# ScalarE copies V's sink columns before, and no longer behind, its rounding of q

**Trace summary.** The page is one execution under the profiler, slowest core; times in us unless marked ns, Lnnn a source line. Parts: engine busy times, 40 slices in busy tenths (PEclk is TensorE's granted clock), DMA queues, the critical chain, the costliest instruction groups (busy, mean ns, idle before and its releaser), DMA issues.

```text
span 1084.2 us, 18550 instructions
## 1 busy us (share of the span) xinstructions
PE 1068.6 (99%) x5797; PEld 918.6 (85%) x5798; DVE 442.5 (41%) x1139; ACT 414.0 (38%) x874; POOL 332.5 (31%) x413
## 2 busy tenths in 40 slices
PE   9999999999999999999999999999999999999998
PEld 9999999988788888888888888888888888888887
DVE  6677767786222252222473333223223323222222
ACT  5887889843222242222362222222222222222222
POOL 8988889954365222112020010001001001000000
PEclk9999999999999999999999999999999999999999
DMA  9987888244711142121230000001001101000001
GB/s 233 219 201 178 209 232 224 88 174 134 270 39 48 43 160 77 48 78 46 100 136 21 20 30 29 19 0 48 19 10 39 29 10 39 0 0 10 30 1 39
DMA packets 59186, 90.22 MB, mean 83 GB/s; under 512 B 7936, under 2 KB 32512, under 8 KB 59136
## 3 DMA queue, kind: packets, MB, share of 16 engines
q1 hardware_dynamic: 53376, 70.72, 23.6%
q0 software_dynamic: 5760, 18.89, 5.1%
HBM read 70.18 MB, written 19.41 MB: 83 GB/s over the span
## 4 chain that ended last, share of the span: by engine, by line
PE 92%; ACT 2%; DMA 2%; DVE 2%; issue 2%; POOL 1%; POOLq 0%; ACTq 0%; DVEq 0%
PE psum L1323 8%; PE psum L1325 8%; PE psum L1324 8%; PE psum L1316 8%; PE psum L1314 8%; PE psum L1315 8%; PE psum L1022 5%; PE psum L1254 4%; PE psum L1260 4%; PE psum L1257 4%; PE psum L1223 4%; PE psum L1227 4%; PE psum L1231 4%; PE psum L997 3%; PE psum L983 2%; PE psum L984 2%
## 5 line engine op out<-in xcount | busy, mean ns | idle before, releaser
L2144 DVE TENSOR_TENSOR g<-psum,g 128x512 f32<-128x512 f32 x96 | 66.3, 692 | 292.2 <-ACT g L1577 292.2
L1577 ACT ACTIVATE g<-psum 128x512 f32<-128x512 f32 x96 | 57.4, 599 | 305.3 <-PE psum L1316 304.5
L1323 PE MATMUL psum<-w_hi,gT_hi 128*128 128x512 f32 x384 | 151.4, 394 | 0.0
L1325 PE MATMUL psum<-w_hi,gT_lo 128*128 128x512 f32 x384 | 149.7, 390 | 0.0
L1324 PE MATMUL psum<-w_lo,gT_hi 128*128 128x512 f32 x384 | 149.6, 390 | 0.0
L1314 PE MATMUL psum<-x2T,win_hi 128*128 (+1 forms) x384 | 149.6, 390 | 0.0
L1316 PE MATMUL psum<-x2T,win_lo 128*128 (+1 forms) x384 | 149.6, 389 | 0.0
L1315 PE MATMUL psum<-x2T,win_hi 128*128 (+1 forms) x384 | 149.5, 389 | 0.0
L952 POOL DMA_INDIRECT out<-o_out,out_rows x20 | 21.5, 1075 | 409.0 <-ACT o_out L1597 404.5
L1022 PE MATMUL psum<-v_sb,pT 128*128 128x74 f32 x704 | 101.4, 263 | 0.6 <-DVE pT L1863 0.6
L1850 DVE CUSTOM_DVE_ANT_0 s_msk<-psum,mask_sb 128x260 f32<-128x260 f32 (+1 forms) x192 | 76.3, 403 | 54.6 <-PE psum L984 29.8
(11 more groups left out here) (315 smaller groups left out, 1905.3 us busy)
## 6 DMA issues: line engine op xcount, KB each, us to landing
qk_raw<-qkT SPq DMA_DIRECT2D x32, 390.0 KB, 5.9
stage<-w SPq DMA_DIRECT2D x12, 1024.0 KB, 7.7
qk_raw<-qkT SPq DMA_DIRECT2D x32, 198.0 KB, 6.5
x<-y_rows SPq DMA_DIRECT2D x24, 256.5 KB, 2.7
vT_sb<-vT SPq DMA_DIRECT2D x16, 384.0 KB, 5.9
v_sb<-vP SPq DMA_DIRECT2D x16, 384.0 KB, 6.2
x_rows<-x_sb SPq DMA_DIRECT2D x16, 384.0 KB, 3.4
win_raw<-w SPq DMA_DIRECT2D x16, 256.0 KB, 3.9
```

The lines of the kernel that those rows point to most:

```text
L1323: pe.matmul(psum[:, OB[t], :], gh, hi, start=(f == 0), stop=False)
L1325: return pe.matmul(psum[:, OB[t], :], gT_lo[:, f % 4, t * P:(t + 1) * P], hi, start=False, stop=(f == F2C - 1))
L2144: dve.tensor_tensor(g32[:, f % 2, :], psum[:, FB[f % 2], :], g32[:, f % 2, :], ALU.mult)\
```

**Starting point.**

| what | value |
| --- | --- |
| median of three runs | 1085.51 us (1084.75 to 1085.57) |
| the profiled execution's own time | 1086.0 us |
| its span in the profile | 1084.2 us |
| PE busy | 1068.6 us (99%) |
| DVE busy | 442.5 us (41%) |
| ACT busy | 414.0 us (38%) |
| POOL busy | 332.5 us (31%) |
| attention | about the first 219 us of the span |
| granted clock of PE | 1.0 of full over the whole span |

**Task.**

```python
scores = scale * np.matmul(q, k.transpose(0, 1, 3, 2))
keep = is_sink | in_window             # is_sink: key < 4; in_window: 0 <= query - key < 128
scores = np.where(keep, scores, -1e9)
a = softmax(scores)
attn = np.matmul(a, v)                 # (4, 8, 768, 64)
x = attn.transpose(0, 2, 1, 3).reshape(3072, 512)
x = moe(x)                             # top-1 of 8 experts: relu(x @ w1[e]) @ w2[e], times the gate
h = x @ w_in
out = (h * sigmoid(1.702 * h)) @ w_out
```

**Modification.** In the step in which both are issued, ACT now does the copy of the sink columns first and the rounding of q second. The shared semaphore therefore counts them in the other order, and the two numbers waited for are changed to fit: PE's is met by the copy of its pair, POOL's by the rounding behind it. No instruction is added or taken away.

```diff
     def spread_count(g):
 
-        return g + 1 + len([k for k in range(g + 1) if rounds_q(k)])
+        return g + 1 + len([k for k in range(g) if rounds_q(k)])
...
                 if by_act:
                     low_k()
                     pool.wait_ge(qk_split, g * 2 - 1)
-                    pool.wait_ge(q_rounded_sinks_spread, spread_count(g // 2) - 1)
+                    pool.wait_ge(q_rounded_sinks_spread, spread_count(g // 2) + 1)
                     low_q()
...
                 g = ahead(b * HT + n, 0)
                 if n < HT and g is not None:
+                    spread_sinks(g)
                     if rounds_q(g):
                         round_q(2 * g)
-                    spread_sinks(g)
```

**Estimate beforehand.** PE was taken to bound the kernel, in the attention too. 1085.5 less 5.6 us of waits gives 1079.9; with a few tenths set against it, the forecast was 1080.2 us, range 1079.2 to 1082.8.

**Outcome.** Run time stayed within half a per cent, down by 0.3%.

| | before | changed |
| --- | --- | --- |
| median of eleven runs | 1085.57 us | 1081.92 us |
| span of the profiled execution | 1084.2 us | 1079.9 us |
| that execution's own time | 1086.0 us | 1081.62 us |

The ratio is 0.997, with a 95% interval of 0.9958 to 0.9982: 3.65 us by the medians. In a later comparison the same two kernels gave 0.9968.

What follows compares the result with a forecast made beforehand.

Steps and rivals of the forecast that it cites:

- The wait would go in all eleven pairs: Attention, PE ahead of the sink columns' product: all eleven waits for ScalarE's copy go, 0.5 us each, 5.6 us in all.
- ScalarE's loss of slack would cost nothing: ScalarE's copy and rounding: rounding ends some 0.3 us later, but ScalarE idles 0.49 us behind the pair, so PE loses nothing.
- A few tenths would be lost, as GpSimd would lose its lead rather than stop PE: Attention: GpSimd, busy 12.43 to 12.61 of 13 us, loses its lead of some microseconds over PE; a few tenths lost.
- a shortage at the splits of q and k at the start of a head: Start of a head: with too little GpSimd lead, part of the gain returns as a wait for the split, about 1082.
- "About 1082" if GpSimd had too little room: Total time in us if part of the gain comes back as a wait for the split at a head's start.
- The rival, that the later rounding of q would delay GpSimd and so PE: GpSimd's low part of q: 0.3 us later per pair, PE waits 11 times 0.5 us, 1085.5 us; within 0.2%: chance 0.12.

**Why the prediction held, and where its sum was off.**

The kernel became faster because PE (TensorE) no longer waits for ScalarE's copy of the sink columns: eleven waits of 0.5 us, 5.6 us in all, fell to none. It became faster by only 3.65 us (1085.57 to 1081.92 us) because PE now reaches one later place, the ranking of the first three batches' tokens, before GpSimd has the running counts for it. It idles 2.4 us there and then runs some 3 us at half the clock, which costs 1.4 us more on the next few steps. With the counts made earlier, wait and half clock are gone and the changed kernel takes 1079.49 us.

- **The wait would go in all eleven pairs: right.** The copy is over at 179.04 us in the changed kernel while PE is still at the products ahead of it, and the product that waited follows without a gap. PE gained more than that on its way to the ranking, 7.1 us. Some 1.4 us of the rest are smaller waits that shrank in this pair of traces: 0.5 us at the gates' products, 0.6 at a ranking in the second batch, 0.3 for ScalarE's exponentials. The second goes with the change, as it is 1.2 us in all three profiles with the old order and 0.6 in all five with the new one; the other two appear with either order, and are not ascribed to it.
- **ScalarE's loss of slack would cost nothing: right.** ScalarE is busy 12.28 of 13 us in place of 11.64, and no wait of PE for it is left in the attention.
- **A few tenths would be lost, as GpSimd would lose its lead rather than stop PE: this step failed.** The term was set at 0.3 us. GpSimd could follow PE by 4.35 us and no further. Its gain came where it had waited for others: for ScalarE's rounding (7.0 us in all, then 4.1) and once for VectorE (2.3 us, then 0.4). In the kernel before, the last of these waits stood at 160 us; from there on GpSimd was busy up to 12.6 of 13 us in both kernels and ran at its own pace, 4.4 us ahead of where it had been, while PE went on gaining. Its reserve at the ranking was 0.39 us. The prediction looked for a shortage at the splits of q and k at the start of a head. That place too was reached: at the last head the split was ready 2.6 us ahead of its use before the change and just in time after it, but the wait in that profile was only 0.2 us. The 2.4 us came at the running counts, which the prediction did not look at.
- **"About 1082" if GpSimd had too little room: the number came true, and by luck.** The forecast gave this figure for a wait at the splits. The measured 1081.92 us has another place, the ranking, and contains a fall of the clock, for which the forecast had no term.
- **The wait at the ranking is what kept the gain small.** With GpSimd's counts made 2.25 us earlier in the changed kernel, the wait and the half clock vanished, and the ratio to the kernel before was 0.9936 in place of 0.9968, or 3.5 us; the medians themselves, 1079.49 and 1081.9 us, lie 2.4 us apart. So the price at the end is known as 2.4 to 3.5 us, less than the 3.8 that wait and half clock add up to in the trace. The same edit in the kernel before gave 0.9997. With the ranking two steps later the ratio was 0.9937 (median 1080.01 us), and 0.9994 in the kernel before. With the new order in only seven pairs of eleven it was 0.9953, no slower than with eleven: the last four exchanges deepened the wait and showed no gain.
- **The rival, that the later rounding of q would delay GpSimd and so PE: not what happened.** GpSimd's waits for the rounding fell from 7.0 to 4.1 us. ScalarE comes to the rounding itself earlier: in the pair looked at it started at 178.95 us in place of 184.97, 6.0 us earlier, more than GpSimd's 4.4.

The clock is the part that no wait list shows. The Trainium skill, "TensorE: Matmul & The Clock Gate", section "What's actually happening", says that a gate sets the clock of the array by how busy it has lately been, at full or at half rate. The trace agrees: 1.00 up to the wait, 0.50 just behind it, then back. What this costs the changed kernel as a whole is not shown. Three of its eighteen executions (eleven at first, seven later) had a mean granted clock of 1.0, and so no such stretch, and took 1081.63 to 1081.92 us, no less than those at 0.998, whose median was 1081.6.

Behind the ranking some of the loss came back in the profiled executions: the turning of the first open rows stands 3.2 us earlier and the end 4.3 us, because a wait of 0.6 us for VectorE's copy and 0.5 of 0.9 us of a wait for gathered rows are gone. The first goes with the wait at the ranking: 0.4 to 0.7 us of it stand in each of the five profiles in which PE waited at most 0.3 us there, and none in the three in which it waited longer. The second ranges from nothing to 1.5 us over the profiles, and stays open.

A second way in which the change can save time was not tried. In the old order the wait for the copy was itself twice followed by half the clock, in the profile of the kernel before with the counts made earlier. Beside the experiments the kernel before ran 34 times, and 20 of these executions had a mean granted clock under 1.0; with the counts earlier, or with seven pairs exchanged, none of ten had. How much of the 3.65 us comes from this is open.

**What to carry to other kernels.**

When a wait goes away, add up how much earlier the bounding engine arrives at every later meeting point, and compare it with the reserve of each partner there; a partner that is busy 97% of the stretch, as GpSimd was here, cannot follow, and look at its rare products too: here the shortage came at counts that are made once. Where the reserve is used up, further gains upstream show nothing at the end until that product is made earlier or used later: here either edit brought 1.9 to 2.4 us by the medians, or 3.4 to 3.5 by the ratios, on top of the change, and nothing without it. The Trainium skill, "Perfetto Trace Analysis", section "Optimization Strategies", advises to speed up the engines that block the critical path; these runs agree, and show that the blocking engine can change when one wait is gone.

**What the hardware showed that was not expected.**

An idle stretch of 2.4 us of PE, amid an attention in which it is otherwise full, was followed by some 3 us at 1.2 GHz. The clock did not fall in the idle time but after the work had begun again: 1.00 from 209 to 211 us, 0.87 from 211 to 212, 0.50 from 212 to 215. So the price stands on instructions behind the wait, as longer durations (0.63 us for two transposes in place of 0.38), and adds 1.4 us to a wait of 2.4 by the time the first open rows are turned. With the ranking two steps later the same was seen behind a wait of 1.5 us for gathered rows near 283 us, with a clock of 0.50 from 286 to 288 us.

A fall of the clock was also seen behind waits of 0.5 us. In the profile of the kernel before with earlier counts, two of the eleven waits of 0.52 us for the copy were followed by a clock of 0.50, and the first cost 1.6 us on the instructions behind it, three times the wait. In the profile of the kernel before itself all eleven left the clock at 1.00. So the length of a wait alone does not tell whether the clock falls.
